# Halo rows from two queues, block 0's sums in four groups, and block 1's first estimates in pairs behind the Silus

### Which function is being tuned?

```python
w = softmax(weight_gen, over the 7 taps)                       # (2, 4096, 8, 7)
attn = sum over k of w[..., k] * x[s - 6 + k]                   # causal mix, 8 heads of 24 columns, D = 192
h = attn @ w_in1;  g = h * sigmoid(h);  x2 = g @ w_out1         # FFN1, 192 -> 2048 -> 192
h = x2 @ w_in2
P = a0 + a1*h + a2*h**2 + a3*h**3
Q = 1 + |b0|*|h| + |b1|*h**2
out = (P / (Q + 1e-6)) @ w_out2                                 # FFN2, 192 -> 2048 -> 192
```

### Which lines change?

Of the four DMAs that bring the halo rows (the six rows ahead of each partition's first), the two of 48 partitions are issued by ScalarE and the two of 15 by SyncE; the second lot of taps is loaded after the first weights, and its softmax on VectorE and ScalarE is done later. The warm-up has 12 transposes for 10. The seven terms of block 0's mix go to TensorE in four groups for five: term 0, then terms 1+2, 3+4 and 5+6, each pair added by VectorE. `in1(1, 2)`, which writes another buffer, waits only for block 0's Silus. In block 1 the estimates of FFN2's steps 0 and 1 are made together, behind `silu(1, 4)`, that of step 2 behind `silu(1, 5)`; VectorE's Newton steps follow them.

```diff
-    WARM = 10
+    WARM = 12
 ...
-            load_taps(1)
-            for lo, hi in HALO_PARTS:
+            for lo, hi in HALO_PARTS[1::2]:
                 sp.dma_start(xc[lo:hi, 0:HALO * D], x_rows[lo - 1:hi - 1, (TPP - HALO) * D:]).then_inc(s_halo, 16)
             load_win(0, w_in1, 0)
             load_wout(0, w_out1, 0)
+            load_taps(1)
 ...
-        FIRST_GROUPS = [(0, 1), (1, 2), (2, 3), (3, 6), (5, 9)]
+        FIRST_GROUPS = [(0, 1), (1, 4), (3, 7), (5, 10)]
 ... TensorE, in1
                 elif only1(b):
                     when(pe, s_silu, i - 1)
+                elif only1(b - 1) and i == 2:
+                    pe.wait_ge(s_silu, STEPS)
 ... ScalarE, body
-                    if i % 2 == 1 and not (late(b - 1) and i == STEPS - 1):
+                    if only1(b - 1) and i == 3:
+                        silu(b, 4)
+                        estimate([(b - 1, 0), (b - 1, 1)])
+                    elif only1(b - 1) and i == 4:
+                        silu(b, 5)
+                        estimate([(b - 1, 2)])
+                    elif i % 2 == 1 and not (late(b - 1) and i == STEPS - 1) and not (only1(b - 1) and i == 1):
                         estimate(pair(b - 1, i - 1))
 ...
-                    elif only1(b - 1) and i == 1:
+                    elif only1(b - 1) and i in (1, 3, 4):
                         pass
 ... ScalarE, before block 0
+            for lo, hi in HALO_PARTS[0::2]:
+                act.dma_start(xc[lo:hi, 0:HALO * D], x_rows[lo - 1:hi - 1, (TPP - HALO) * D:]).then_inc(s_halo, 16)
             taps_exp(0)
             act.wait_ge(s_const, 1)
-            taps_exp(1)
             split_win_hi(0, 0)
             split_win_hi(0, 1)
             act.wait_ge(s_heads0, 1)
             nc.scalar.activation(xa_hi[0][:, :], x1_psum(0)[:, 0, :], ACT.Copy).then_inc(s_x1_hi, 1)
+            taps_exp(1)
 ... VectorE, mix_first
                 term(0)
-                taps_dve(1, False)
 ...
                 term(1)
                 term(2)
+                add(1, 2, 3)
                 term(3)
                 term(4)
-                add(3, 4, 5)
+                add(3, 4, 6)
                 term(5)
                 dve.wait_ge(s_acc0, 1)
                 term(6)
-                add(5, 6, 8)
+                add(5, 6, 9)
 ... VectorE, body, after the numerator and denominator of step i-1
+                    elif only1(b - 1) and i in (1, 2):
+                        pass
+                    elif only1(b - 1) and i == 3:
+                        for step in [(b - 1, 0), (b - 1, 1)]:
+                            refine_start(*step)
+                        for step in [(b - 1, 0), (b - 1, 1)]:
+                            refine_end(*step)
+                    elif only1(b - 1) and i == 4:
+                        divide(b - 1, 0)
+                        divide(b - 1, 1)
+                        refine_start(b - 1, 2)
+                        refine_end(b - 1, 2)
+                        divide(b - 1, 2)
                     elif i % 2 == 1:
 ... VectorE, before block 0, behind split_win_lo(0, 0)
+            taps_dve(1, False)
```

### Where does the old version spend its time?

How to read it: one execution, slowest core, us unless ns; L and a number is a source line. 1 busy time by engine, 2 the same in 40 slices (tenths; PEclk the granted TensorE clock), 3 DMA queues, 4 the chain that set the end, 5 groups by cost and what they waited for, 6 DMA issues and landing times.

```text
span 1319.4 us, 18247 instructions
## 1 busy us (share of the span) xinstructions
PE 1297.9 (98%) x6942; PEld 1181.8 (90%) x6942; DVE 1190.2 (90%) x1145; ACT 1010.0 (77%) x1017; POOL 2.9 (0%) x9
## 2 busy tenths in 40 slices
PE   9989999999999999999999999999999999999888
PEld 8879999999999999999999999999999999999777
DVE  7996998989989899898989989899898999987998
ACT  3586887777787877877877877877977877878975
POOL 0000000000000000000000000000000000000000
PEclk9999999999999999999999999999999999999999
DMA  9200000000000001000000000000000000000000
GB/s 276 75 31 0 1 13 30 12 30 0 12 30 12 30 0 41 1 12 30 12 30 0 12 30 12 30 0 17 24 12 30 12 30 0 12 0 13 1 0 25
DMA packets 11233, 30.89 MB, mean 23 GB/s; under 512 B 1230, under 2 KB 5582, under 8 KB 10828
## 3 DMA queue, kind: packets, MB, share of 16 engines
q1 hardware_dynamic: 11212, 30.60, 7.1%
HBM read 24.31 MB, written 6.29 MB: 23 GB/s over the span
## 4 chain that ended last, share of the span: by engine, by line
PE 89%; DVE 6%; ACT 2%; issue 2%; DMA 0%; DVEq 0%; ACTq 0%
PE y L372 46%; PE h L361 41%; DVE den L735 1%; DVE den L728 1%; DVE den L740 1%; DVE num L719 1%; PE y L391 0%; ACT g L542 0%; PE h L334 0%; PE y L334 0%; DVE num L747 0%; PE y L396 0%; ACT inv L575 0%; DVE late_g L765 0%; ACT num L560 0%
## 5 line engine op out<-in xcount | busy, mean ns | idle before, releaser
L372 PE MATMUL y<-wout,g 128*128 128x192 f32 x2048 | 353.5, 326 | 0.0
L372 PEld LDWEIGHTS y<-wout,g 128*128 128x128 f32 x2048 | 338.1, 190 | 8.8
L372 PE MATMUL y<-wout,num 128*128 128x192 f32 x1920 | 331.7, 326 | 1.7 <-DVE num L747 1.5
L372 PEld LDWEIGHTS y<-wout,num 128*128 128x128 f32 x1920 | 315.2, 190 | 2.5 <-DVE num L747 1.8
L542 ACT ACTIVATE g<-h 128x1024 f32<-128x1024 f32 x128 | 131.4, 1027 | 172.6 <-PE h L361 161.9
L711 DVE TENSOR_TENSOR num<-num,sq 128x1024 f32<-128x1024 f32 x128 | 156.5, 1222 | 67.0 <-ACT num L560 66.9
L361 PE MATMUL h<-x_a_hi,win_a_hi 128*128 128x512 f32 x504 | 177.0, 433 | 12.9 <-DVE num L719 6.1
L735 DVE SCALAR_TENSOR_TENSOR den<-den,inv 128x1024 f32<-128x1024 f32 x127 | 150.0, 1219 | 30.6 <-ACT inv L580 30.6
L550 ACT ACTIVATE sq<-h 128x1024 f32<-128x1024 f32 x124 | 126.7, 1022 | 60.9 <-PE h L361 60.4
L728 DVE SCALAR_TENSOR_TENSOR den<-sq,babs,den 128x1024 f32<-128x1024 f32 x128 | 163.6, 1278 | 0.5
L719 DVE SCALAR_TENSOR_TENSOR num<-h,aneg,num 128x1024 f32<-128x1024 f32 x124 | 159.0, 1282 | 3.0
(11 more groups left out here) (96 smaller groups left out, 1082.9 us busy)
## 6 DMA issues: line engine op xcount, KB each, us to landing
late_g<-in_x_dram SPq DMA_DIRECT2D x14, 960.0 KB, 4.7
out_dram<-y2s SPq DMA_DIRECT2D x15, 384.0 KB, 2.3
late_g<-in_weight_gen_dram SPq DMA_DIRECT2D x1, 1568.0 KB, 12.0
wout<-in_moe_w_out_dram SPq DMA_DIRECT2D x4, 384.0 KB, 7.5
wout<-in_moe_w_out_dram SPq DMA_DIRECT2D x1, 1536.0 KB, 22.1
num<-in_moe_w_in_dram SPq DMA_DIRECT2D x4, 256.0 KB, 6.8
num<-in_moe_w_in_dram SPq DMA_DIRECT2D x8, 128.0 KB, 6.9
den<-in_moe_w_in_dram SPq DMA_DIRECT2D x1, 1024.0 KB, 14.8
```

The costliest lines, as they stand in the source:

```text
L372: last = nc.tensor.matmul(y[:, j // 2, (j % 2) * D:(j % 2 + 1) * D], g[:, q * NT + j * P:q * NT + (j + 1) * P], wout[n][:, f, :], start=(f ...
```

### How long did it take before?

| | |
|---|---|
| time, median of 3 (range) | 1321.19 us (1319.64 to 1321.97) |
| profiled execution: time, span | 1321.24 us, 1319.4 us |
| granted TensorE clock, mean of the span | 0.996 |
| busy: TensorE, VectorE, ScalarE | 98%, 90%, 77% |
| chain that ended last: TensorE, VectorE, ScalarE, issue | 89%, 6%, 2%, 2% |
| TensorE's waits from 0 to 240 us | 4.6 us for a Silu (4 times, longest 3.3), 1.5 us for the identity, 0.6 us for a term of the mix |
| one Newton instruction on 128x1024 (L735, L740) | 1219 ns, 1218 ns |
| one table load | 1.28 us |

### What was predicted before the run?

TensorE was taken to bound nearly the whole span; 1321.2 - 1.4 (start) + 1.2 (block 1) gave about 1321.0 us, no change that matters, 8 times in 10 between 1318.6 and 1323.2.

### Did it help?

Change in run time: +0.12%.

The changed kernel takes 1323.14 us (median of 20 runs, 1321.88 to 1324.63), the kernel before 1321.55 us (20 runs, 1319.64 to 1323.28). The ratio is 1.0012, 95% interval 1.0007 to 1.0018: 1.6 us slower, clear of zero and inside the 0.2% band.

The account below looks back on a forecast made before the run.

Parts of the forecast that it names:

- a gain of 1.4 us at the start: Block 0's start: nine VectorE instructions after an earlier halo end near 15.1, last group 1.7 us earlier, softmax returns 0.3.
- a loss of 1.2 us in block 1: Block 1: TensorE waits later and runs slowly after that wait; 1.2 us lost (0.5 to 2.2).
- nothing anywhere else: Rest of the kernel: only TensorE's idle and slow stretches at the start and in block 1 can change the time.
- the wait for a Silu (3.30 us) would go: Block 1: the Silu at 95.55 moves ahead of estimates and table loads, near 88.0, so TensorE's 3.30 us wait goes.
- the Newton steps would hold back step 3's numerator: Block 1, VectorE: four Newton instructions and two numerator ones from 93.5 end near 100.7, against 101.23 before.
- TensorE would then wait 5.5 us for it until 100.7: Block 1, before in2 of step 4: TensorE, done with in1 by about 95.2, waits some 5.5 us for the numerator.
- a slow `in2`: Block 1, step 4: in2 starts 0.6 us earlier but takes about 4.5 us instead of 3.0, perhaps slow matmuls behind.
- The relaxed wait of `in1(1, 2)`: in1(1, 2): its relaxed wait gives under 0.1 us, since the split of x2 comes last.
- the halo is there at about 6.7 us instead of 8.45: Start: with two queues and the second taps out of the way, the halo comes at about 6.7 us instead of 8.45.

### Why was the prediction wrong?

The forecast was no change that matters: a gain of 1.4 us at the start, a loss of 1.2 us in block 1, and nothing anywhere else. The kernel became 1.6 us slower. That 1323.14 us still lies within the stated 1318.6 to 1323.2 is owed to the width of that range, not to the sum.

**The main cause of the loss is the new order of block 1: TensorE's wait was moved and lengthened, not removed, and the slow clock behind it now falls on work that nothing hides.** With the new order of block 1 alone the kernel took 1322.79 us against 1321.41. With the same order, and 19 useless matmuls in the wait that only keep TensorE busy, it took 1320.11 us. The 2.7 us between the two are, for 2.5 us in the traces, the price of a clock at 0.50 under `in2` of step 4 and the `out2` behind it (7.61 us against 5.09). The Trainium skill, TensorE: Matmul & The Clock Gate, section "Why this matters for your kernels", advises against long idle gaps between bursts of matmuls, since the clock drops in them; the traces agree, with a granted clock of 0.50 behind a 5.5 us wait and 1.00 where that wait was filled.

The kernel before has such a slow stretch too, from 95.7 to 102.5 us, around the end of its 3.30 us wait. There it lies mostly under `in1` of step 5, which ends at 101.26, just when the numerator that the next `in2` needs is done (101.23); `in2` and `out2` behind it took 5.57 us, only 0.5 more than at full clock. The old order hid the slow clock behind VectorE; the new one starts `in2` 0.9 us sooner after the first FFN matmul and pays more for it and its `out2`: 2.04 us more with block 1 alone, 1.05 in the profiled execution of the changed kernel.

**Right: what block 1 would do, and its size.** It was forecast that the wait for a Silu (3.30 us) would go, that the Newton steps would hold back step 3's numerator, that TensorE would then wait 5.5 us for it until 100.7, and that a slow `in2` would cost 1.2 us net. Measured: a wait of 5.55 us until 100.88, and a net loss in block 1 of 0.13 us in the profiled execution of the changed kernel and of 1.00 to 1.15 us in three others with the new order. The relaxed wait of `in1(1, 2)`, forecast at under 0.1 us, brought the next `out1` 0.25 us nearer to the first FFN matmul (49.28 us behind it against 49.53); TensorE then waits for the numerator all the same.

**Wrong: the gain at the start.** The failing step is the estimate that with two queues, and the second taps out of the way, the halo is there at about 6.7 us instead of 8.45, and with it the 1.4 us. In the changed kernel the last part of the halo landed at 8.66 us, in the kernel before at 8.35. The first FFN matmul started at 19.46 and 19.10 us in two executions with the new loads, and at 17.88 to 18.95 in four with the old ones: no gain, and by the medians a loss of 0.8 us that is not clear of zero (the new start alone took 1322.19 us against 1321.41, its ratio 1.0004 between 0.9995 and 1.0013). Three things were overlooked:

- Two of the four parts of the halo stayed on SyncE's queue, behind x, and the mix needs all four. ScalarE's two parts landed at 4.71 and 7.03 us, SyncE's two at 7.68 and 8.66. With the shares of the two queues exchanged the last part, again on SyncE's queue, landed at 7.93.

- The DMA engines were already busy. From 3 to 7 us their busy share is about 1.0 in every kernel here (0.92 to 1.12); for the kernel before and after, from 3 to 5 and from 5 to 7 us (last two figures: DMA share, GB/s):

```profile
3.00:5.00 2.00, 2.00 (x11) 2.00 (x11) 1.44 (x5) 0.39 (x1) 0.79 (x2) 1.00 1.01 328
5.00:7.00 2.00, 1.45 (x7) 1.15 (x7) 1.90 (x5) 0.00 (x0) 0.00 (x0) 1.00 1.01 203
```

```profile
3.00:5.00 2.00, 2.00 (x11) 2.00 (x11) 0.00 (x0) 0.00 (x0) 0.80 (x2) 1.00 1.12 236
5.00:7.00 2.00, 1.30 (x10) 1.11 (x9) 1.35 (x4) 0.39 (x1) 0.00 (x0) 1.00 1.02 212
```

  The share is not a rate, as the GB/s show; but a second queue hardly moved more bytes either (in the first 9 us 1.73 MB before, 1.57 in the changed kernel, 1.81 with the queues' shares exchanged). It let part of the halo overtake what is needed sooner: the first taps were used from 5.10 us instead of 2.98, and x took 6.86 us to land instead of 3.58. With all halo loads on one queue the first taps were back at 2.85, with 135 KB on the other queue they came at 3.66. The Trainium skill, DMA: Bandwidth & Descriptors, section "Issuing engines are not separate DMA queues", says that loads issued from several engines run on the same DMA engines and interleave, and that only the time of issuing is saved; the three times of the first taps agree.

- The second taps ahead of the halo were not what held it. With the halo on one queue and the second taps moved behind the weights, the terms that need it started at 8.25 us, against 8.44 to 9.32 in four executions with the old loads: far from 6.7. So the four groups and the earlier second group of terms had no early halo to work with.

**How the shares add up.** The start alone (0.8 us by the medians) and block 1 alone (1.4 us) make 2.2 us, against 1.6 measured with an interval of 0.9 to 2.4. Where the time goes can be read from the profiled executions, one of each kernel (us):

| kernel | first FFN matmul at | from there to `out1` of step 4 in block 1 | from there to the last `out2` |
|---|---|---|---|
| before | 18.95 | 87.91 | 1206.12 |
| changed | 19.46 | 88.04 | 1206.47 |
| changed, halo on one queue | 18.69 | 88.91 | 1207.17 |
| changed, the queues' shares exchanged | 18.46 | 89.06 | 1207.37 |
| new start alone | 19.10 | 87.99 | 1206.21 |
| new block 1 alone | 18.77 | 89.06 | 1207.24 |
| new block 1 alone, wait filled | 17.88 | 86.55 | 1207.43 |
| before, 0.9 us later from the loop on | 18.45 | 87.38 | 1207.69 |

The last column is a term that the forecast put at nothing: it said that only the start and block 1 can change the time. With the new order of block 1 the rest takes 0.35 to 1.31 us more than in the kernel before. There TensorE waits about 4.4 us for a numerator, and the clock is at 0.50 behind that wait, from 1266.5 to 1269.9 us in the kernel before and from 1266.3 to 1273.2 with block 1 alone. Why it lasts longer stays open: the end was as slow where the wait in block 1 was filled, and with a mere delay it was 0.7 us slower beyond the delay, while that kernel's median grew by about the delay. So the new order of block 1 costs 1.4 us in the median, but how much of that is lost in block 1 and how much at the end is not shown, and neither is whether the start costs anything: its share lies between nothing and 0.8 us by the medians.

### What carries over to other kernels?

Before a wait is taken away, follow each engine's order to the next place where TensorE must stop: here the same chain of estimates and Newton steps ended 0.4 us earlier than before (0.9 us counted from the first FFN matmul), so that was all the order could give, and TensorE paid for arriving early with a longer single wait and a slower clock behind it. Ask also what the slow stretch behind a wait lies on: under work that another engine outlasts it cost about 0.5 us here, on the chain itself 2.5. In this kernel the wait that could not be shortened was cheaper with TensorE kept at work in it, even with matmuls that nobody reads. And before a load that must land whole is spread over queues, ask what its last part stands behind, and look at the DMA engines' busy share: where it was 1.0, a second queue only changed who was late.

### What did the runs show of the hardware that was not expected?

- 19 identity matmuls, 4.40 us of useless work, made the kernel with the new block 1 2.7 us faster (1322.79 to 1320.11); in the traces 2.5 us of it is the clock under the work behind the wait.
- How much the clock costs behind the same wait differs between executions. After 5.55 and 5.54 us of idle time TensorE began again at 100.88 and 100.22 us; the clock stayed at 0.50 until 104.4 in the one and until 105.8 in the other, and block 1 cost 0.13 and 1.15 us. One profiled execution does not give such a price.
- The mean clock of an execution does not tell where it was lost. It was 0.996 in the kernel before and 0.993 with block 1 alone, but from 60 to 110 us, around block 1, it is 0.93 in both; they differ at the end (0.96 and 0.91 from 1262 to 1300 us).
- A delay of 0.9 us ahead of the loop (four matmuls) cost 1.0 us in the median (1321.38 to 1322.37), although in its trace the slow stretch at the end of the kernel was longer (1264.4 to 1271.2 us, against 1266.5 to 1269.9 in the kernel before).
